# Attention running sums as two fp32r products over high and low halves, with the interleaving slots laid out anew

**Profiler page.** One profiled execution on the slowest core, in us unless ns is written; L12 is line 12 of the kernel. 1 busy time (PEld: TensorE's weight loads), 2 busy tenths in 40 slices (PEclk: granted clock), 3 DMA queues, 4 the chain that ended last, 5 costly groups with the idle time before them and its releaser, 6 DMA issues.

```text
span 766.9 us, 10572 instructions
## 1 busy us (share of the span) xinstructions
PE 728.8 (95%) x4340; PEld 642.9 (84%) x4340; DVE 361.2 (47%) x539; ACT 320.0 (42%) x498; POOL 72.4 (9%) x36
## 2 busy tenths in 40 slices
PE   1499999999999999999999999999999999999996
PEld 0288889999999999999888888888888888888884
DVE  5988677897877963447523122121221212122123
ACT  8795556876686665347232112221113211111110
POOL 0000000000000000000043000430106401011010
PEclk9999999999999999999999999999999999999998
DMA  9920110111120000014060033000230000000211
GB/s 285 277 63 1 42 33 31 42 25 39 43 63 1 1 21 2 1 43 124 1 194 15 0 96 94 4 15 1 75 103 15 14 1 15 0 15 1 55 42 44
DMA packets 41259, 37.12 MB, mean 48 GB/s; under 512 B 2567, under 2 KB 39670, under 8 KB 41206
## 3 DMA queue, kind: packets, MB, share of 16 engines
q1 hardware_dynamic: 41206, 36.39, 15.7%
HBM read 33.98 MB, written 2.38 MB: 47 GB/s over the span
## 4 chain that ended last, share of the span: by engine, by line
PE 92%; ACT 2%; DVE 2%; issue 1%; DMA 1%; SPq 0%; DVEq 0%; ACTq 0%
PE h_bank L1222 12%; PE h_bank L1224 12%; PE h_bank L1223 12%; PE o_s L1273 6%; PE o_s L1282 6%; PE o_s L1276 6%; PE x_bank L1282 4%; PE x_bank L1276 4%; PE x_bank L1273 4%; PE o_s L1234 3%; PE x_bank L1114 3%; PE x_bank L1120 2%; PE x_bank L1167 2%; PE h_bank L1219 2%; PE x_bank L1159 2%; PE x_bank L1184 1%
## 5 line engine op out<-in xcount | busy, mean ns | idle before, releaser
L1064 DVE SCALAR_TENSOR_TENSOR gel<-h_bank,geh 128x512 fp32r<-128x512 f32 x96 | 66.5, 693 | 294.1 <-ACT geh L836 294.1
L1222 PE MATMUL h_bank<-xh,wl 128*128 128x512 f32 (+1 forms) x528 | 186.4, 353 | 0.0
L836 ACT ACTIVATE geh<-h_bank 128x512 fp32r<-128x512 f32 x96 | 57.5, 599 | 301.4 <-PE x_bank L1282 157.5
L1224 PE MATMUL h_bank<-xh,wh 128*128 128x512 f32 (+1 forms) x528 | 179.9, 341 | 0.0
L1223 PE MATMUL h_bank<-xl,wh 128*128 128x512 f32 (+1 forms) x528 | 179.9, 341 | 0.0
L1222 PEld LDWEIGHTS h_bank<-xh,wl 128*128 128x128 f32 x528 | 99.9, 189 | 12.3
L1223 PEld LDWEIGHTS h_bank<-xl,wh 128*128 128x128 f32 x528 | 99.9, 189 | 12.2
L1224 PEld LDWEIGHTS h_bank<-xh,wh 128*128 128x128 f32 x528 | 99.7, 189 | 11.3
L681 POOL TENSOR_TENSOR wl<-w_raw,wh 128x768 fp32r<-128x768 f32 x24 | 44.1, 1841 | 515.3 <-ACT wh L808 515.2
L812 ACT ACTIVATE sp<-sp 128x512 f32<-128x512 f32 x48 | 30.3, 632 | 58.3 <-DVE sp L1000 58.3
L1000 DVE TENSOR_SCALAR sp<-h_bank 128x512 uint32<-128x512 uint32 x48 | 33.1, 689 | 31.2 <-PE h_bank L1224 29.6
(11 more groups left out here) (203 smaller groups left out, 1150.7 us busy)
## 6 DMA issues: line engine op xcount, KB each, us to landing
w_raw<-weights SPq DMA_DIRECT2D x96, 192.0 KB, 3.5
share<-shares SPq DMA_DIRECT2D x12, 256.0 KB, 3.4
b_v<-v_rows SPq DMA_DIRECT2D x5, 384.0 KB, 3.2
b_ai<-im_rows SPq DMA_DIRECT2D x4, 384.0 KB, 3.8
b_ar<-re_rows SPq DMA_DIRECT2D x4, 384.0 KB, 3.3
b_k<-k_rows SPq DMA_DIRECT2D x4, 384.0 KB, 3.3
b_q<-q_rows SPq DMA_DIRECT2D x4, 384.0 KB, 4.1
out_t<-acc SPq DMA_DIRECT2D x8, 192.0 KB, 2.5
```

What stands on the lines that cost most here:

```text
L836: act.activation(geh[:, g % NG, :], tile_bank(g), ACT.Relu).then_inc(ge_hi, 1)
L1064: dve.scalar_tensor_tensor(gel[:, g % NG, :], tile_bank(g), 0.0, geh[:, g % NG, :].bitcast(F32), ALU.max, ALU.subtract).then_inc(ge_lo, 1)
L1222: pe.matmul(dst, w_l[:, k, :], xh[:, k, cols], start=k == 0, stop=False)
L1224: mm = pe.matmul(dst, w_h[:, k, :], xh[:, k, cols], start=False, stop=k == KC - 1)
```

**Timings so far.**

- time, median of 3 runs (lowest to highest): 768.41 us (767.77 to 770.22)
- profiled execution, its own time: 768.64 us
- its span, first to last instruction: 766.9 us
- granted TensorE clock, mean: 0.997
- TensorE matmul busy: 728.8 us (95%)
- VectorE busy: 361.2 us (47%)
- ScalarE busy: 320.0 us (42%)
- GpSimd busy: 72.4 us (9%)
- matmul records of the running sums, pairs 2 to 6 (two per sum): 20 of logarithms, 20 of phases

**Task.**

```python
# q, k, v, a_re, a_im: [2, 8, 768, 48]
mag = np.sqrt(a_re * a_re + a_im * a_im)
scale = np.minimum(mag, 0.999) / (mag + 1e-06)
a_re_n, a_im_n = (a_re * scale, a_im * scale)
for t in range(S):
    ar, ai = (a_re_n[:, :, t, :, None], a_im_n[:, :, t, :, None])
    new_re = ar * S_re - ai * S_im
    new_im = ar * S_im + ai * S_re
    kv = np.einsum('bhd,bhe->bhde', k[:, :, t], v[:, :, t])
    S_re, S_im = (new_re + kv, new_im)
    y[:, :, t] = np.einsum('bhd,bhde->bhe', q[:, :, t], S_re)
x = y.transpose(0, 2, 1, 3).reshape(1536, 384)
h = x @ w_in                                     # 384 -> 2048
x = (np.maximum(h, 0.0) + np.log1p(np.exp(-np.abs(h)))) @ w_out   # 2048 -> 384
p = domain_probs / (domain_probs.sum(-1, keepdims=True) + 1e-09)
for e in range(4):                               # 384 -> 1024 -> 384
    out += p[:, e:e + 1] * (np.maximum(x @ w1[e], 0.0) @ w2[e])
```

**Patch.** For every pair but the first, ScalarE rounds the input of a running sum to fp32r (the high half), VectorE subtracts that from the input to get the low half, also fp32r, and TensorE adds the product of an fp32r copy of `tri` with each half in the same PSUM bank. The first pair keeps its f32 products. The halves use buffers that are free at that time (`t0`, `t1` and `t3` seen as fp32r; for the second pair parts of `xh`). The slots of all pairs' operations and of the weight splits are laid out anew.

```diff
 STAGES = dict(
-    sq=2, m2=3, lnm2=3, rmag=3, mag0=4, magerr=5, lneps=5, mag=6, halfmin=5, absre=5, logr=6, den=6, row_l=6, lnden=6,
-    rden0=9, denerr=10, rden=10, sum_l=(7, 8), tan=10, neg=10, e_l=(6, 8), end_l=(7, 8), trig=10, atan=10, signed=11,
-    theta=11, row_p=12, k_e=8, q_e=13, sum_p=(13, 15), frac=(14, 16), sin=16, q=(17, 19), k=(17, 19), turn=(19, 26),
+    sq=2, m2=3, lnm2=3, rmag=3, mag0=4, magerr=5, lneps=4, mag=6, halfmin=4, absre=5, logr=5, den=7, row_l=6, lnden=8,
+    rden0=8, denerr=10, rden=10, sum_l=(7, 8), tan=10, neg=7, e_l=(7, 9), end_l=(7, 12), trig=10, atan=10, signed=11,
+    theta=11, row_p=12, k_e=15, q_e=10, sum_p=(14, 15), frac=(14, 16), sin=16, q=(17, 19), k=(18, 19), turn=(19, 26),
...
+    l_hi=6, l_lo=7, p_hi=12, p_lo=13)
 STAGES_OF = {
     0: dict(
-        sq=(0, 0), m2=(0, 0), lnm2=(0, 1), rmag=(1, 1), lneps=(5, 5), mag0=(0, 2), magerr=(0, 10), halfmin=(5, 12),
-        logr=(5, 13), mag=(2, 11), absre=(6, 9), den=(5, 12), lnden=(8, 15), rden0=(14, 16), denerr=(15, 20),
-        rden=(16, 20), tan=(17, 23), neg=(15, 22), sum_l=(4, 10), e_l=(15, 17), end_l=(16, 25), trig=20, log=28,
-        atan=(22, 22), signed=(22, 23), theta=(22, 23), k_e=(23, 23), q_e=(17, 19), sum_p=(17, 28), frac=(23, 27),
-        sin=(26, 28), q=(28, 30), k=(28, 30), turn=(33, 37), score=(35, 39), second=(36, 40), intra=((38,) * 8, (42,)
-        * 8), ys=(42, 46), x=(49, 49), kv=(51, 55)),
+        sq=(0, 0), m2=(0, 0), lnm2=(0, 0), rmag=(1, 1), lneps=(3, 7), mag0=(0, 1), magerr=(1, 6), halfmin=(2, 7),
+        logr=(10, 11), mag=(8, 10), absre=(3, 8), den=(8, 13), lnden=(5, 14), rden0=(7, 17), denerr=(17, 20),
+        rden=(19, 20), tan=(21, 22), neg=(9, 19), sum_l=(0, 9), e_l=(9, 17), end_l=(23, 28), trig=25, log=29,
+        atan=(25, 26), signed=(22, 22), theta=(23, 25), k_e=(14, 20), q_e=(15, 22), sum_p=(22, 29), frac=(25, 26),
+        sin=(29, 29), q=(27, 33), k=(30, 34), turn=(30, 38), score=(34, 40), second=(35, 41), intra=((40,) * 8, (41,)
+        * 8), ys=(41, 45), x=(46, 50), kv=(52, 55)),
     1: dict(
-        sq=4, m2=2, lnm2=7, rmag=7, mag0=10, magerr=10, lneps=8, mag=11, halfmin=27, absre=9, logr=28, den=15,
-        row_l=28, lnden=18, rden0=18, denerr=20, rden=20, sum_l=(33, 39), tan=26, neg=31, e_l=(37, 40), end_l=(37,
+        sq=1, m2=3, lnm2=4, rmag=4, mag0=10, magerr=10, lneps=8, mag=11, halfmin=17, absre=15, logr=27, den=17,
+        row_l=30, lnden=18, rden0=22, denerr=21, rden=22, sum_l=(37, 40), tan=23, neg=30, e_l=(38, 42), end_l=(39,
...
+        8), ys=(62, 70), kv=(62, 70), x=(62, 70), l_hi=30, l_lo=33, p_hi=41, p_lo=43),
     2: dict(
...
-HI_SLOT = (-48, -42, -41, -34, -32, -26, -14, -13, -6, 3, 14, 21, 23, 24, 24, 28)
-LO_SLOT = (4, 4, 5, 9, 9, 9, 11, 11, 11, 17, 19, 23, 25, 27, 27, 29)
+HI_SLOT = (-48, -46, -46, -38, -28, -22, -10, -9, -8, 2, 15, 16, 23, 24, 25, 27)
+LO_SLOT = (5, 5, 5, 7, 11, 12, 13, 13, 13, 19, 20, 20, 24, 25, 28, 29)
...
+        halves = ExitStack()
+        t0_r, t1_r = sb("t0_r", [P, B, DM], F32R, halves), sb("t1_r", [P, B, DM], F32R, halves)
+        t23_r = sb("t23_r", [P, 2, B, DM], F32R, halves)
+        halves.close()
+        t0, t1 = sb("t0", [P, B, DM], F32, att), sb("t1", [P, B, DM], F32, att)
...
+        second_r = [xh[:].rearrange("p k t -> p (k t)")[:, i * B * DM:(i + 1) * B * DM].rearrange(
+            "p (b d) -> p b d", b=B) for i in (0, 1, 3)]
...
+        def halves_of(p):
+            return second_r if p == 1 else (t0_r[:], t1_r[:], t23_r[:, 1])
...
+                if p and at(p, s, "l_hi"):
+                    if p == 1:
+                        act.wait_ge(loaded_c, 16)
+                        act.copy(tri_r[:], tri).then_inc(tri_set, 1)
+                    wait(act, "row_l", p)
+                    act.copy(halves_of(p)[1], w3[:, :, :]).then_inc(done["l_hi"], 1)
+                if p and at(p, s, "p_hi"):
+                    wait(act, "row_p", p)
+                    wait(act, "sum_l", 2 * p + 2)
+                    act.copy(halves_of(p)[1], w0[:, :, :]).then_inc(done["p_hi"], 1)
...
+                if p and at(p, s, "l_lo"):
+                    wait(dve, "l_hi", p)
+                    dve.tensor_tensor(halves_of(p)[2], w3[:, :, :], halves_of(p)[1].bitcast(F32), ALU.subtract
+                                      ).then_inc(done["l_lo"], 1)
...
+                if p and at(p, s, "p_lo"):
+                    wait(dve, "p_hi", p)
+                    dve.tensor_tensor(halves_of(p)[0], w0[:, :, :], halves_of(p)[1].bitcast(F32), ALU.subtract
+                                      ).then_inc(done["p_lo"], 1)
...
-                        wait(pe, "row_l" if p else "logr", p or n)
+                        wait(pe, "l_lo" if p else "logr", p or n)
+                        if p == 1 and c == 0:
+                            pe.wait_ge(tri_set, 1)
...
-                        pe.matmul(sum_of(n, 0), tri, w3[:, c, :], start=True, stop=True).then_inc(done["sum_l"], 1)
+                        running_sum(n, 0, halves_of(p)[1][:, c, :], halves_of(p)[2][:, c, :], w3[:, c, :], "sum_l")
...
-                        wait(pe, "row_p" if p else "theta", p or n)
+                        wait(pe, "p_lo" if p else "theta", p or n)
...
-                        pe.matmul(sum_of(n, 1), tri, w0[:, c, :], start=True, stop=True).then_inc(done["sum_p"], 1)
+                        running_sum(n, 1, halves_of(p)[1][:, c, :], halves_of(p)[0][:, c, :], w0[:, c, :], "sum_p")
...
+            def running_sum(n, phase, high, rest, whole, name):
+
+                if n > 2:
+                    pe.matmul(sum_of(n, phase), tri_r[:], high, start=True, stop=False)
+                    mm = pe.matmul(sum_of(n, phase), tri_r[:], rest, start=False, stop=True)
+                else:
+                    mm = pe.matmul(sum_of(n, phase), tri, whole, start=True, stop=True)
+                mm.then_inc(done[name], 1)
```

More of the change, by code:

```diff
@@ L68 @@
+    theta=11, row_p=12, k_e=15, q_e=10, sum_p=(14, 15), frac=(14, 16), sin=16, q=(17, 19), k=(18, 19), turn=(19, 26),
     score=(20, 27), second=(21, 29), inter=((21,) * 2 + (22,) * 6, (29,) * 4 + (30,) * 3 + (31,) * 1), intra=((22,) *
-    1 + (23,) * 5 + (24,) * 2, (31,) * 1 + (32,) * 1 + (33,) * 6), ys=(24, 34), kv=(24, 34), x=(25, 34), log=10)
+    1 + (23,) * 5 + (24,) * 2, (31,) * 1 + (32,) * 1 + (33,) * 6), ys=(24, 33), kv=(24, 34), x=(25, 34), log=10,
+    l_hi=6, l_lo=7, p_hi=12, p_lo=13)
@@ L77 @@
-        * 8), ys=(42, 46), x=(49, 49), kv=(51, 55)),
-    1: dict(
-        sq=4, m2=2, lnm2=7, rmag=7, mag0=10, magerr=10, lneps=8, mag=11, halfmin=27, absre=9, logr=28, den=15,
-        row_l=28, lnden=18, rden0=18, denerr=20, rden=20, sum_l=(33, 39), tan=26, neg=31, e_l=(37, 40), end_l=(37,
[L81 to L84, removed]
@@ L85 @@
-    2: dict(
[L86 to L91, removed]
-}
@@ new lines @@
+        sin=(29, 29), q=(27, 33), k=(30, 34), turn=(30, 38), score=(34, 40), second=(35, 41), intra=((40,) * 8, (41,)
+        * 8), ys=(41, 45), x=(46, 50), kv=(52, 55)),
+    1: dict(
+        sq=1, m2=3, lnm2=4, rmag=4, mag0=10, magerr=10, lneps=8, mag=11, halfmin=17, absre=15, logr=27, den=17,
+        row_l=30, lnden=18, rden0=22, denerr=21, rden=22, sum_l=(37, 40), tan=23, neg=30, e_l=(38, 42), end_l=(39,
+        44), trig=-1, atan=28, log=-1, signed=32, theta=39, row_p=39, k_e=44, q_e=50, sum_p=(49, 50), frac=(49, 50),
+        sin=54, q=(54, 58), k=(54, 59), turn=(56, 63), score=(56, 64), second=(57, 65), inter=((57,) * 7 + (58,) * 1,
+        (65,) * 4 + (67,) * 1 + (69,) * 1 + (70,) * 2), intra=((58,) * 1 + (59,) * 1 + (60,) * 1 + (62,) * 5, (70,) *
+        8), ys=(62, 70), kv=(62, 70), x=(62, 70), l_hi=30, l_lo=33, p_hi=41, p_lo=43),
@@ new lines @@
+    2: dict(
+        STAGES, sq=1, m2=0, lnm2=2, rmag=5, mag0=15, magerr=16, lneps=8, mag=18, halfmin=11, absre=18, logr=18, den=19,
+        row_l=19, lnden=20, rden0=22, denerr=22, rden=23, sum_l=(21, 23), tan=24, neg=23, e_l=(22, 22), end_l=(22,
+        26), trig=24, atan=24, signed=25, theta=27, row_p=27, k_e=27, q_e=27, sum_p=(29, 30), frac=(29, 30), sin=29,
+        q=(30, 32), k=(35, 35), turn=(35, 41), score=(36, 44), second=(37, 45), inter=((37,) * 2 + (39,) * 6, (45,) *
+        4 + (46,) * 1 + (48,) * 3), intra=((39,) * 6 + (40,) * 2, (48,) * 2 + (50,) * 6), ys=(40, 50), kv=(41, 50),
+        x=(41, 50), log=24, l_hi=20, l_lo=20, p_hi=27, p_lo=28),
+}
@@ L139, in build @@
         keep = cst[:, 2 * P:2 * P + CHUNKS + 1]
-        bias = sb("bias", [P, 3])
+        bias, tri_r = sb("bias", [P, 3]), sb("tri_r", [P, P], F32R)
         half_pi, ln_bias, one = [bias[:, i:i + 1] for i in range(3)]
@@ L164, in build @@
         att = ExitStack()
-        b_ar, b_ai, b_q, b_k, b_v, t0, t1, growth = [sb(n, [P, B, DM], F32, att) for n in (
-            "b_ar", "b_ai", "b_q", "b_k", "b_v", "t0", "t1", "growth")]
+        b_ar, b_ai, b_q, b_k, b_v, growth = [sb(n, [P, B, DM], F32, att) for n in (
+            "b_ar", "b_ai", "b_q", "b_k", "b_v", "growth")]
```

(6 more changed lines are left out.)

**Predicted.** The prediction took TensorE to set the time where the change acts: 768.4 us less 7.0 us for 20 cheaper sums plus 1 us charged for the opening gives 762.4 us, between 758.5 and 767 us.

**Outcome.** About level: a run takes 0.42% less time than it did.

| | before | after |
|---|---|---|
| time, median | 768.41 us | 765.67 us (765.52 to 766.36, 5 runs) |
| ratio, 95% interval | | 0.9958 (0.9946 to 0.9969) |
| span of the profiled execution | 766.9 us | 763.8 us |
| first MLP product starts at | 54.43 us | 54.30 us |
| first output product of the experts starts at | 377.64 us | 374.43 us |

The change makes the kernel 2.7 us (0.4%) faster by the medians and 3.2 us by the ratio (0.0042 x 768.4). Nearly all of it lies between the first tile of the MLP and the experts' first output product: that stretch takes 323.2 us before and 320.1 us after (the last two rows of the table, subtracted). The opening before it is 0.1 us shorter and the experts behind it are 0.2 us longer.

What follows compares the result with a forecast made beforehand.

Steps and rivals of the forecast that it cites:

- TensorE sets the time where the change acts, and VectorE and ScalarE have room: Between 150 and 250 us, TensorE was taken as busy all the time, VectorE 79% and ScalarE 71%.
- An f32 sum costs 0.71 us and its replacement 0.36, so 0.35 us are saved per sum: At each running sum, two 384-column fp32r products of 0.18 us replace two f32 instructions costing 0.71 us, saving 0.35 us.
- All 20 sums lie where TensorE is nearly full, so 7.0 us are saved: Five pairs, two chunks, two kinds: 20 sums, all behind 37 us, each saving 0.35 us, 7.0 us in all.
- The halving work and the new slots cost 1 us: In the opening, the second pair's first halves and the first pair's new slots could shift dense work; 1 us charged.
- The longer chain before each sum hides behind the tiles: In the steady stretch, the longer chain before each sum, about 1.8 us, should hide behind the tiles.
- strongest way to the other side: Second-pair work ahead of the first pair's chain on VectorE, plus later waits on late halves: 10 us lost, about 771.

**Why the prediction was right on the direction and too large in size.**

The forecast was a gain of 6.0 us, to 762.4 us. The measured gain is 2.7 us (768.41 to 765.67 us; 3.2 us by the ratio of 0.9958, interval 0.9946 to 0.9969). **Its main cause is TensorE time: the two fp32r products replace an f32 sum in the stretch where TensorE is full.** With the products alone put back to f32 and all else of the change kept, the kernel took 770.56 us, 5.1 us more by the ratios (1.0024 against 0.9958) and 4.8 us more by the spans. Slots and halving work together give back 1.8 us of that (1.0024 against the kernel before).

- *TensorE sets the time where the change acts, and VectorE and ScalarE have room.* Right. Between 150 and 250 us TensorE was busy 99.98 of 100 us before and 99.51 after, while VectorE went from 79.0 to 82.2 us and ScalarE from 71.0 to 75.8 us. The 16 us of work that these two gained over the kernel (7.3 and 8.8 us) cost about 2 us of time.

- *An f32 sum costs 0.71 us and its replacement 0.36, so 0.35 us are saved per sum.* Each price holds in one place, and they are not the same place. Behind 48-column f32 products, where most of the sums stand, an f32 sum takes 0.71 us and the two fp32r products 0.44: the second 0.18 us (151.98 to 152.16), as forecast for 384 columns, but the first 0.26 us (151.72 to 151.98). Behind fp32r products of the MLP, where one sum stands, the two take 0.35 us (154.31 to 154.66), and the f32 sum in the same place of the kernel with f32 products takes 0.64. So the first wide product behind the small ones costs 0.07 to 0.08 us more, f32 or fp32r. The forecast took the f32 price with that surcharge and the fp32r price, from the middle of a run, without it. The saving is 0.28 to 0.29 us in both places, and 0.28 us per sum with the two traces laid over each other. The Trainium skill, in "FP8 and Floating Point Precision", section TensorE Precision Notes, says that true FP32 takes four passes through the array; by 384 columns at 2.4 GHz, the level at which the granted clock stood, that is an estimate of 0.64 us. The trace has 0.64 behind fp32r products and 0.71 behind the small ones.

- *All 20 sums lie where TensorE is nearly full, so 7.0 us are saved.* This step failed most. Four of the 20, the second pair's, run at 40 to 52 us, ahead of the first MLP tile. With all running sums back in f32 that tile starts at 54.9 us and with fp32r products at 54.3 us, but behind it TensorE waits 1.0 and 1.4 us for the rotated queries, and when they are there 0.15 us of the difference is left. With the second pair's sums back in f32, and without their halving work, the kernel took 765.60 us, ratio 0.9959, the same as with them changed. The forecast took "nearly full" for a limit (before, TensorE was busy 11.67 of 12 us from 38 to 50 us), but that stretch is tied to the chain of vector and scalar work of the first two pairs: most of what TensorE saves there it spends waiting. The 7.0 us are thus 4 x 0.35 = 1.4 us too many for the opening and 16 x 0.07 = 1.1 us too many for the size of a sum, which leaves 16 x 0.28 = 4.5 us.

- *The halving work and the new slots cost 1 us.* The direction was right, the size too small: 1.8 us by the ratios, 1.7 us by the spans. The new slots alone, with f32 sums and no halving, took 770.03 us (ratio 1.0013, interval 1.0003 to 1.0024) with a span of 766.5 us against 766.9 before. So they bring no gain of their own. The ratios put 1.0 us on the slots and 0.8 on the halving, the spans -0.4 and 2.1 us, and the granted clock decides most of it: with the slots alone, five executions at a mean clock of 0.997 or more took 768.6 us in the median, as the kernel before (768.8), and six at 0.994 took 770.5. At like clock the slots cost nothing and the halving about 2 us, where 1 us was charged for both. By the traces half of it arises in the opening: the second pair's first transposes wait for its rotated queries until 57.4 us with halving work and until 56.4 us without (both with f32 sums), in a stretch where ScalarE of the changed kernel is busy 9.9 of 10 us. In the stretch up to 300 us the trace after the change shows 0.5 us of waits for low halves.

- *The longer chain before each sum hides behind the tiles.* True with the slots of the change, and in none of the other layouts tried. With the same sums in the old slots, the rounding and the subtraction close ahead of each sum, the kernel took 796.8 us (ratio 1.0377): TensorE waited 9.8 us for low halves and 3.5 us for carried rows between 62 and 300 us, its first MLP tile started 7.3 us late, and its mean granted clock was 0.982 instead of 0.997, which over 793.8 us of span is worth 12 us of full clock (0.015 x 793.8). With the new sums in three pairs only and four old slots moved it took 772.6 us (1.0054), and with the old opening ahead of the new steady slots 777.8 us (1.0107). The forecast's strongest way to the other side, dense work that starts later plus waits on late halves, did not happen with the layout of the change. Waits on late halves appear in all three of these layouts, and a late start in two of them (61.7 and 61.3 us instead of 54.4). The forecast treated the slots as a small charge; they are worth nothing by themselves, and yet the new layout is the only one of the four tried in which the products pay. That some other, smaller change of the slots would also do was not ruled out; two partial layouts were tried.

The sum by what was measured: 4.5 us saved at 16 sums, up to 5.1 by the ratios, less 1.8 us for slots and halving, gives 2.7 to 3.3 us; the medians say 2.7, the ratio 3.2 and the spans 3.1.

**What to carry to other kernels.**

Count a saving only at the places where the engine is the limit, and ask of each place separately: high busy time in an opening that hangs on a chain is not a limit. When an f32 product is split into fp32r halves, read the price of the old and of the new product in the same surroundings, since a difference of prices from two places is a saving that neither place has. Price the rounding and subtraction as a chain across two engines that needs several tiles of lead. Where the ratio of the times and the spans of single profiles disagree, look at the granted clock of every execution before giving up on the split. In a list schedule of in-order engines a layout that does nothing alone can be what makes another change pay, so test the parts both alone and together.

**What the runs showed of the hardware.**

- The first fp32r product of 384 columns behind 48-column f32 products took 0.26 us, the second 0.175 us; behind fp32r products both took 0.175 us. An f32 product of 384 columns shows as two records; behind the same 48-column products they took 0.39 and 0.32 us, behind fp32r products 0.32 us each. The Trainium skill, in "TensorE: Matmul & The Clock Gate", section Back-to-back issue gap, gives N / 2.4 + 2.5 ns as the spacing of isolated single products at the full clock, by which an estimate for 384 columns is 0.163 us; the trace has 0.175 in a stream, and the measurement decides.
- Short waits were followed by stretches of lower clock, and so cost more than themselves. In the kernel with the new sums in the old slots TensorE was busy in full between 134 and 138 us, then 3.64 of 4 us with a granted clock of 0.77, and between 142 and 146 us it was busy in full at 0.50, that is 1.2 GHz. In the kernel with the old opening the clock stood at 0.50 from 50 to 58 us after TensorE had been busy 1.74 of 4 us. The Trainium skill, in "TensorE: Matmul & The Clock Gate", section Part 1: The HAM clock gate, names these two levels, half and full rate; the traces agree. Neither the kernel before nor the changed one fell to the lower level between 51 and 750 us (1.00 in the records of both).
